# Attention: the shared transpose behind the values, and one copy for a tile's probabilities and the outputs of the unit before

## What was changed

The first tile's last transpose, the chunk of 128 columns that both tiles share, goes behind the values of the unit before. It lies in PSUM between the first tile's other four chunks and those values' outputs, and one ScalarE copy of 768 columns now takes all three to `prob_t`, which has grown by 128 columns for them; the copies to `o_t` and `tails_t` go, except one for the last unit. The wait on them in front of the first scores' second half goes too. The outputs of a left-over unit are laid out like the others' (the slot in the partitions, the side in the columns), so that one matmul turns them back in place of four, and the cleared `tails_t` of GpSimd goes.

```diff
@@ -160,7 +163,7 @@
 
     if c == KEY_CHUNKS - 1:
         return MAIN, 8 + slot
-    return (MAIN + 128) * slot + 128 * c, 4 * slot + c
+    return SECOND_AT_P * slot + 128 * c, 4 * slot + c
 
 
 def last_tiles(u):
...
@@ -299,6 +300,10 @@
             host, at = (u + 1, PSUM_BANK + 128) if u < UNITS - 1 else (u, SECOND_MAIN)
             return scores[host % 2][:, at:at + 128]
 
+        def made_sb(u):
+
+            return prob_t[:, (u + 1) % 2, MADE_AT:SECOND_AT_P]
+
         def back_ps(u, n=2 * O_COLS):
 
             host, at = (u + 3, 2 * PSUM_BANK) if u < UNITS - 1 else (u, SECOND_MAIN + 128)
@@ -397,12 +402,12 @@
                         last = nc.tensor.matmul(made_ps(u)[D * slot:D * (slot + 1), :], v_in[:, p % 2, chunk, t // 4, :],
                                                 prob_t[:, u % 2, at:at + 128], start=(c == 0), stop=(c == KEY_CHUNKS - 1))
             else:
-                for slot, (p, t) in enumerate(tiles):
+                for side in range(2):
                     for c in range(KEY_CHUNKS):
-                        for side in range(2):
+                        for slot, (p, t) in enumerate(tiles):
                             at, chunk = probs_of(slot, c)
                             at += TAIL * side
-                            last = nc.tensor.matmul(made_ps(u)[D * side:D * (side + 1), TAIL * slot:TAIL * (slot + 1)],
+                            last = nc.tensor.matmul(made_ps(u)[D * slot:D * (slot + 1), TAIL * side:TAIL * (side + 1)],
                                                     v_in[:, p % 2, chunk, side, :], prob_t[:, u % 2, at:at + TAIL],
                                                     start=(c == 0), stop=(c == KEY_CHUNKS - 1))
             last.then_inc(s_o, 1)
@@ -414,15 +419,16 @@
             tiles = unit_tiles(u)
             if w in (0, 4):
                 pe.wait_ge(s_back, tiles[0][0] + 1)
-            pe.wait_ge(s_o_t, u + 1)
+            if u < UNITS - 1:
+                pe.wait_ge(s_pt_sb, 2 * (u + 1) + 2)
+            else:
+                pe.wait_ge(s_o_t, 1)
             if w != TAILS_AT:
-                last = nc.tensor.matmul(back_ps(u), o_t[:, u % 2, :],
-                                        back[:, tiles[0][0] % 2, :, :].rearrange("p s d -> p (s d)"), start=True, stop=True)
+                turning = back[:, tiles[0][0] % 2, :, :]
             else:
-                for slot in range(2):
-                    for side in range(2):
-                        last = nc.tensor.matmul(back_ps(u)[:, O_COLS * slot:O_COLS * (slot + 1)], tails_t[:, slot, :],
-                                                back[:, slot, side, :], start=(side == 0), stop=(side == 1))
+                turning = back[:].rearrange("p a s d -> p (a s) d")[:, 0:4:3, :]
+            last = nc.tensor.matmul(back_ps(u).rearrange("p (s d) -> p s d", s=2), made_sb(u), turning,
+                                    start=True, stop=True)
             if u == RANKS_AT:
                 last = early_ranks(pe)
             elif u == TOKENS_AT:
@@ -497,24 +503,34 @@
             def first_scores(u):
 
                 g = 2 * u
-                scores_tile(g, ((0, HALF),))
-                if u >= 3:
-                    pe.wait_ge(s_o_t, u - 2)
-                scores_tile(g, ((HALF, SEQ),)).then_inc(s_scores, 1)
+                scores_tile(g, ((0, HALF), (HALF, SEQ))).then_inc(s_scores, 1)
 
             def score_cols(u, slot, key0, key1):
 
                 at = (FIRST_AT, SECOND_AT)[slot] + key0
                 return scores[u % 2][:, at:at + key1 - key0]
 
-            def probs_t(u, slot):
-
-                pe.wait_ge(s_prob, 2 * u + 2 - slot)
+            def turned(u, slot, c):
                 first, to = ((0, 0), (MAIN + 128, SECOND_MAIN))[slot]
-                for c in range((KEY_CHUNKS, 4)[slot]):
-                    last = nc.tensor.transpose(scores[u % 2][:, to + 128 * c:to + 128 * (c + 1)],
-                                               expo[:, u % 2, first + 128 * c:first + 128 * (c + 1)], ident[:])
+                return nc.tensor.transpose(scores[u % 2][:, to + 128 * c:to + 128 * (c + 1)],
+                                           expo[:, u % 2, first + 128 * c:first + 128 * (c + 1)], ident[:])
+
+            def second_probs_t(u):
+
+                pe.wait_ge(s_prob, 2 * u + 1)
+                for c in range(4):
+                    last = turned(u, 1, c)
                 last.then_inc(s_pt, 1)
+
+            def first_probs_t(u):
+
+                pe.wait_ge(s_prob, 2 * u + 2)
+                for c in range(4):
+                    turned(u, 0, c)
+
+            def shared_probs_t(u):
+
+                turned(u, 0, 4).then_inc(s_pt, 1)
 
             def embeddings_scale():
 
@@ -540,14 +556,15 @@
             second_scores(1)
             first_scores(1)
             for u in range(UNITS):
-                probs_t(u, 1)
+                second_probs_t(u)
                 if u >= 3:
                     turn_back(pe, u - 3)
                 if 1 <= u < UNITS - 1:
                     first_scores(u + 1)
-                probs_t(u, 0)
+                first_probs_t(u)
                 if u >= 1:
                     values(pe, u - 1)
+                shared_probs_t(u)
                 if u + 2 < UNITS:
                     second_scores(u + 2)
             pe.wait_ge(s_o_sb, UNITS - 4)
@@ -571,26 +588,19 @@
                     act.wait_ge(s_o, u)
                 elif u >= 2:
                     act.wait_ge(s_o, u - 1)
-                src = slice(0, MAIN + 128) if slot == 0 else slice(SECOND_MAIN, SECOND_MAIN + MAIN)
-                dst = slice(0, MAIN + 128) if slot == 0 else slice(MAIN + 128, P_COLS)
+                if slot == 0 and u >= 3:
+                    act.wait_ge(s_turned, u - 2)
+                end = SECOND_AT_P if u >= 1 else MADE_AT
+                src = slice(0, end) if slot == 0 else slice(SECOND_MAIN, SECOND_MAIN + MAIN)
+                dst = slice(0, end) if slot == 0 else slice(SECOND_AT_P, STORED_COLS)
                 nc.scalar.activation(prob_t[:, u % 2, dst], scores[u % 2][:, src], ACT.Copy).then_inc(s_pt_sb, 1)
 
-            def outputs_out(u):
-
-
+            def last_outputs_out():
+
+                u = UNITS - 1
                 act.wait_ge(s_o, u + 1)
-                if u >= 2:
-                    act.wait_ge(s_turned, u - 1)
-                if u % PER_COUPLE != TAILS_AT:
-                    last = nc.scalar.activation(o_t[:, u % 2, :], made_ps(u), ACT.Copy)
-                else:
-                    if u == TAILS_AT:
-                        act.wait_ge(s_tails, 1)
-                    for side in range(2):
-                        rows = slice(D * side, D * (side + 1))
-                        last = nc.scalar.activation(tails_t[rows, :, TAIL * side:TAIL * (side + 1)],
-                                                    made_ps(u)[rows, :].rearrange("p (a t) -> p a t", a=2), ACT.Copy)
-                last.then_inc(s_o_t, 1)
+                act.wait_ge(s_turned, u - 1)
+                nc.scalar.activation(made_sb(u), made_ps(u), ACT.Copy).then_inc(s_o_t, 1)
 
             def turned_out(u):
                 act.wait_ge(s_turned, u + 1)
@@ -662,8 +672,6 @@
                 exp_tile(2 * u)
                 if u >= 1:
                     transposed_out(2 * u - 2)
-                if u >= 2:
-                    outputs_out(u - 2)
                 transposed_out(2 * u + 1)
                 if u >= 3:
                     turned_out(u - 3)
@@ -673,9 +681,8 @@
                 if u in SQUARES_AT:
                     square(SQUARES_AT.index(u))
             transposed_out(2 * UNITS - 2)
-            outputs_out(UNITS - 2)
             turned_out(UNITS - 3)
-            outputs_out(UNITS - 1)
+            last_outputs_out()
             turned_out(UNITS - 2)
             turned_out(UNITS - 1)
 
@@ -878,10 +885,7 @@
             pool.wait_ge(s_const, 1)
             nc.gpsimd.affine_select(out=ident[:], in_=ident[:], compare_op=ALU.not_equal, fill=1.0, base=0,
                                     pattern=[[-1, 128]], channel_multiplier=1).then_inc(s_const, 1)
-            nc.gpsimd.memset(tails_t[:], 0.0).then_inc(s_tails, 1)
-
             pool.wait_ge(s_const, 2)
-            pool.wait_ge(s_tails, 1)
             pool.wait_ge(s_square, 1)
             pool.wait_ge(s_es, 3)
             nc.gpsimd.tensor_tensor(es[:, 2:3], es[:, 2:3], es[:, 0:1], ALU.mult).then_inc(s_es, 1)
```

More of the change, by code:

```diff
@@ L110 @@
 P_COLS = 2 * MAIN + 128
+MADE_AT = MAIN + 128
+SECOND_AT_P = MADE_AT + 128
+STORED_COLS = SECOND_AT_P + MAIN
 SECOND_MAIN = 1536
@@ L216, in attention @@
         qt = sb_above("qt", [128, 2, Q_COLS], F32R)
-        o_t = sb_above("o_t", [128, 2, 128])
-        tails_t = sb_above("tails_t", [128, 2, 128])
+        back = sb_above("back", [128, 2, 2, O_COLS])
         hole = [weights.x_start - 4096]
@@ L230, in attention @@
         expo = sb("expo", [128, 2, 2 * SEQ])
-        prob_t = sb("prob_t", [128, 2, P_COLS])
```

(4 more changed lines are left out.)

## The program it belongs to

```python
def _attn_ref(q, k, v, tau):                 # q, k, v: (4, 8, 576, 64) f32
    scale = 1.0 / np.sqrt(q.shape[-1])
    scores = scale * np.matmul(q, k.transpose(0, 1, 3, 2))
    thresh = np.max(scores, axis=-1, keepdims=True) - tau
    scores = np.where(scores >= thresh, scores, -1000000000.0)
    scores = scores - np.max(scores, axis=-1, keepdims=True)
    attn = np.exp(scores)
    attn = attn / (np.sum(attn, axis=-1, keepdims=True) + 1e-09)
    return np.matmul(attn, v).astype(np.float32)

# reference(): x = attention output as (2304, 512)
#   x = _moe_ref(x, ...)     8 experts, 512 -> 1024 -> 512, top 1
#   return _moe2_ref(x, ...) silu(x @ w_gate) * (x @ w_val) @ w_out, width 1536
```

## Where the time went without the edit

| | before |
|---|---|
| median of 3 runs | 1029.84 us |
| profiled execution, its own time | 1030.27 us |
| its span in the trace | 1028.7 us |
| granted TensorE clock, mean | 0.999 |
| busy: TensorE, its weight loads | 1013.4 us (99%), 910.6 us (89%) |
| busy: VectorE, ScalarE, GpSimd | 529.6, 469.9, 321.7 us |
| share of TensorE in the chain that ended last | 91% |
| one transpose, L515 | 273 ns |
| copy of a first tile's probabilities, L576, 640 columns | 707 ns |
| copy of a second tile's, L576, 512 columns | 598 ns |
| copy of a unit's outputs, L585, 128 columns | 273 ns |
| 200 to 300 us: TensorE, VectorE, ScalarE, GpSimd busy | 98.1, 83.0, 78.1, 67.8 us |

### Its profile

One profiled execution on the slowest core, in us unless ns is written; L12 is line 12 of the kernel. 1 busy time (PEld: TensorE's weight loads), 2 busy tenths in 40 slices (PEclk: granted clock), 3 DMA queues, 4 the chain that ended last, 5 costly groups with the idle time before them and its releaser, 6 DMA issues.

```text
span 1028.7 us, 19756 instructions
## 1 busy us (share of the span) xinstructions
PE 1013.4 (99%) x6893; PEld 910.6 (89%) x6894; DVE 529.6 (51%) x1009; ACT 469.9 (46%) x844; POOL 321.7 (31%) x367
## 2 busy tenths in 40 slices
PE   7999999999999999999999999999999999999998
PEld 6899999988987888888888999999999999999997
DVE  7787888889868745525525443223223223223222
ACT  7788888887766545524425422212212212212212
POOL 7898888978623322212101000100100100100101
PEclk9999999999999999999999999999999999999999
DMA  5524435423315836636423220100100100100000
GB/s 200 182 96 170 152 114 168 144 92 137 134 57 205 278 115 222 221 126 245 142 105 124 94 72 1 62 1 1 62 1 2 62 1 1 62 1 1 32 1 31
DMA packets 39014, 100.63 MB, mean 98 GB/s; under 512 B 3273, under 2 KB 5961, under 8 KB 38929
## 3 DMA queue, kind: packets, MB, share of 16 engines
q1 hardware_dynamic: 32864, 78.13, 22.2%
q0 software_dynamic: 5904, 21.26, 6.0%
q10 hardware_dynamic: 160, 0.08, 0.0%
HBM read 84.50 MB, written 14.95 MB: 97 GB/s over the span
## 4 chain that ended last, share of the span: by engine, by line
PE 91%; DVE 2%; POOL 2%; issue 2%; ACT 1%; DMA 1%; ACTq 1%; DVEq 0%; SPq 0%; POOLq 0%
PE hb L1560 15%; PE yp L1530 10%; PE hp L1508 10%; PE hp L1578 10%; PE scores L481 8%; PE gp L1560 7%; PE vp L1560 7%; PE scores L397 7%; PE scores L515 6%; PE xb L1578 5%; PE hb L1523 1%; PE scores L419 1%; PE scores L405 1%; PE xb L1496 1%; DVE expo L708 1%
## 5 line engine op out<-in xcount | busy, mean ns | idle before, releaser
L1483 POOL DMA_INDIRECT out<-stage,out_row x18 | 17.6, 975 | 398.5 <-ACT stage L1780 395.1
L692 DVE TENSOR_REDUCE neg_max<-scores 128x1 f32<-128x576 f32 x144 | 106.9, 749 | 32.2 <-PE scores L481 31.7
L708 DVE SCALAR_TENSOR_TENSOR expo<-scores,thresh,expo 128x576 f32<-128x576 f32 x144 | 112.0, 815 | 11.8 <-ACT expo L564 5.3
L576 ACT ACTIVATE prob_t<-scores 128x512 f32<-128x512 f32 (+1 forms) x144 | 94.0, 653 | 38.9 <-PE scores L515 20.4
L564 ACT ACTIVATE expo<-scores,neg_max 128x576 f32<-128x576 f32 x144 | 104.4, 744 | 15.4 <-DVE neg_max L692 14.2
L481 PE MATMUL scores<-kt_hi,qt 128*128 128x288 f32 x320 | 102.8, 338 | 1.7 <-POOL kt_lo L922 1.7
L515 PE MATMUL scores<-ident,expo 128*128 128x128 f32 x648 | 94.6, 273 | 3.8 <-DVE expo L708 3.5
L1560 PE MATMUL hb<-f_xt_hi,w_hi 128*128 128x384 f32 x288 | 97.4, 338 | 0.0
L1560 PE MATMUL hb<-f_xt_hi,w_lo 128*128 128x384 f32 x288 | 96.6, 335 | 0.0
L1560 PE MATMUL hb<-f_xt_lo,w_hi 128*128 128x384 f32 x288 | 96.5, 335 | 0.0
L1898 DVE TENSOR_TENSOR act_in<-gp,sig 128x384 f32<-128x384 f32 x36 | 20.1, 557 | 134.8 <-ACT sig L1767 134.8
(11 more groups left out here) (335 smaller groups left out, 2491.6 us busy)
## 6 DMA issues: line engine op xcount, KB each, us to landing
stage<-in_moe_w SPq DMA_DIRECT2D x18, 1024.0 KB, 6.3
stage_more<-in_moe_w SPq DMA_DIRECT2D x14, 1024.0 KB, 7.9
v_in<-in_v SPq DMA_DIRECT2D x16, 640.0 KB, 3.9
q_raw<-in_q SPq DMA_DIRECT2D x30, 320.0 KB, 4.1
k_raw<-in_k SPq DMA_DIRECT2D x32, 288.0 KB, 3.4
ys<-y_out POOLq DMA_DIRECT2D x21, 256.5 KB, 3.2
stage<-in_moe_w_val SPq DMA_DIRECT2D x3, 1024.0 KB, 5.1
rows<-ys POOLq DMA_DIRECT2D x3, 769.5 KB, 4.7
```

What stands on the lines that cost most here:

```text
L576: nc.scalar.activation(prob_t[:, u % 2, dst], scores[u % 2][:, src], ACT.Copy).then_inc(s_pt_sb, 1)
L692: V.tensor_reduce(neg_max[:, g % 4, 0:1], tile_scores(scores, g), AX, ALU.max, negate=True).then_inc(s_max, 1)
L708: V.scalar_tensor_tensor(probs, tile_scores(scores, g), thresh[:, g % 4:g % 4 + 1], probs, ALU.is_ge, ALU.mult, accum_out=sums[:, p % 2, r ...
```

## Expected

TensorE was taken to bound the kernel where the change acts, so only its own stream counts. 1029.8 - 5.2 (left-over units) + 1.4 (stalls) + 0.3 (last unit) = 1026.3 us, range 1023.8 to 1030.2 us.

## Timing with the edit

Change in run time: -0.72%.

The kernel now takes 1023.17 us (median of 4 runs, 1022.66 to 1023.78), beside 1029.96 us before: a ratio of 0.9928, with a 95% interval of 0.9916 to 0.9941. That is 6.8 us less, where 3.5 us less had been forecast. The profiled execution took 1022.66 us, with a span of 1021.1 us, against 1030.27 and 1028.7 us.

A forecast was written before the change was run, and what follows sets the result against it.

The forecast's parts named there:

- The gain of the left-over units: TensorE's turning back of eight left-over units: 0.89 us each falls to an ordinary unit's 0.24 us, saving 8 x 0.65 = 5.2 us.
- the new place of the shared transpose: On TensorE, moving the fifth transpose behind the values adds no matmuls; its order was taken to cost nothing.
- the stalls of the merged copy: TensorE's scores wait for ScalarE's later, longer copy: 0.02 us in most units, 1.4 us in all.
- The slack of the merged copy: Between ScalarE's copy and the scores needing its banks: 0.31 us before, about 0.05 us left, about a semaphore's need.
- The last unit: Behind the last unit, the lone transpose and the longer copy add about 0.3 us.
- ScalarE's lighter load: ScalarE loses a 273 ns copy in each of 72 units, the other grows about 109 ns; ScalarE isn't what ends last.

## Afterwards

### Why the forecast of a gain was right and its size too small

- **Main cause of the measured outcome.** The left-over units: one matmul turns their outputs back in place of four. With that alone the kernel took 1024.47 us on each of two occasions, beside 1031.84 and 1030.79 us before (ratios 0.9929 and 0.9940); the whole change took 1023.17 and 1024.27 us (ratios 0.9928 and 0.9939). In the trace of this part alone the eight steps concerned (a step is the time from one unit's values to the next unit's) shrink from 34.72 to 29.88 us.
- **The gain of the left-over units, forecast at 8 x 0.65 = 5.2 us.** Right in mechanism and nearly in size: 4.9 us in the trace of the whole change, 4.8 us in that of this part alone. One of the eight steps (to unit 43) gave only 0.2 us: TensorE's weight loads, which had no such wait before, now wait 0.40 us there for GpSimd's part of the keys (`kt_lo`). The shorter stream ran into it.
- **Missed: the step to unit 51.** The prediction asked what TensorE's own stream loses, not what its earlier phase does to VectorE and GpSimd. One step became 0.8 us shorter (4.72 to 3.90 us), because a small VectorE operation met a GpSimd one that had less left to run: it was 1.35 us long before, 0.48 us after, and each time ended within 0.10 us behind GpSimd's. With the shared transpose doubled, which delays the stream again, it was back at 1.28 us and the step at 4.57 us. So this comes of where the two operations meet, not of the change itself.
- **The step that failed: the new place of the shared transpose was taken to change nothing, and the stalls of the merged copy to cost 1.4 us.** In the trace the 54 steps in which nothing else changed became 2.2 us shorter, where stalls of 1.4 us had been forecast over all units. Of the 4.2 us by which the attention gained more than the forecast 3.5 us, these terms are 3.6 us. A transpose costs 0.11 us in front of the values, but 0.06 us behind them, where TensorE changes from 64-column to 128-column tiles and its weight loads pause for 0.17 us anyway; a second transpose in the same place cost 0.11 us. With the order alone the ordinary step fell from 3.73 to 3.68 us; with all of the change but the order it stayed at 3.73 us.
- **The slack of the merged copy.** It was rightly read as nearly used up: the copy's slack before the scores that need its banks, 0.31 us before the change, was forecast at 0.05 us and is 0.08 us in one unit of the trace after (copy from 219.46 us, 0.81 us long; load of the scores at 220.35 us) and 0.12 us in the next. The stall was forecast too large: 0.02 us in most units, 1.4 us in all. With the order alone the ordinary step is 3.68 us, with the merged copy too it is 3.68 and 3.70 us in turn, and over the 54 steps nothing is left of it (207.51 and 207.48 us).
- **The last unit, forecast at 0.3 us more.** Right: the last step grew from 2.24 to 2.54 us.
- **ScalarE's lighter load.** That it isn't what ends last was right. The kernel with the merged copy in the old order has the same ordinary steps as the kernel before (209.67 and 209.68 us in 54 steps).
- **What reached the end.** In the first profile nearly all of the attention's 7.7 us did (the spans are 1028.7 and 1021.1 us). Timed side by side with the left-over units alone, however, the whole change was only 0.2 us faster. The order's 2 us are there in the steps of every trace that has it; at the end they are as large as what the start (29.45 to 31.72 us), the last unit and the later stages (730.2 to 731.7 us) vary by. The same kernel that first took 1023.17 us took 1024.27 us when timed again on another occasion, so part of the distance from the forecast of 1026.3 us may be chance. With the order alone the kernel was 0.2% faster (ratio 0.9984, interval 0.9974 to 0.9994), while all of the change but the order took 1025.65 us, 1.2 us more than the left-over units alone at the same timing; what costs this is open.

### What to carry to other kernels

Where TensorE is the bound, count its instructions in the rare units too: here four small matmuls that one could replace cost 0.65 us more each time, while taking a copy of 273 ns per unit off ScalarE, which had slack, shortened no step. The pause of 0.17 us in the weight loads where the tile size changes stayed when work was moved, but the first transpose moved behind it cost 0.06 us in place of 0.11 us; the distance between the starts of the weight loads, before and after, shows such things to a hundredth of a microsecond. A shorter stream on one engine can uncover a wait for another, as for GpSimd in one of the eight steps, and move meetings of the others. When a gain of 2 us is certain in the steps of a loop and not at the end, time both kernels side by side before the gain is counted.

### What the runs showed of the hardware that was not expected

- A transpose of a 128x128 f32 block costs 0.11 us in a row of transposes, and 0.06 us as the first instruction after matmuls of another tile size, behind the same pause of 0.17 us in the weight loads; a second one there costs 0.11 us.
- The same VectorE operation of 72 columns took 0.17 to 1.40 us, according to the moment at which it met a GpSimd operation: in eight traces it ended 0.08 to 0.10 us behind that one's end. The long meetings lengthened a step of the loop by 0.8 to 1.0 us.
